# Attention feeding two MLPs: unsplit probabilities, values as fp32 products in column halves

**Profiler page.** One profiled execution on the slowest core, in us unless ns is written; L12 is line 12 of the kernel. 1 busy time (PEld: TensorE's weight loads), 2 busy tenths in 40 slices (PEclk: granted clock), 3 DMA queues, 4 the chain that ended last, 5 costly groups with the idle time before them and its releaser, 6 DMA issues.

```text
span 677.5 us, 12208 instructions
## 1 busy us (share of the span) xinstructions
PE 652.7 (96%) x4692; PEld 622.9 (92%) x4692; DVE 488.1 (72%) x966; ACT 358.6 (53%) x627; POOL 278.6 (41%) x227
## 2 busy tenths in 40 slices
PE   6899999999999998999999999999899999999997
PEld 5698888888898888999999999999899999999996
DVE  3798989998898983783433343335888888888886
ACT  3587878878797885431211122334544454445443
POOL 3878878787887457990000004774200000000000
PEclk8799999999999999999999999999899999999999
DMA  8656474635545003550000001332000010001001
GB/s 243 199 158 136 137 181 120 166 89 159 125 144 136 1 2 125 170 178 26 1 1 0 1 1 63 124 125 94 0 1 1 1 47 0 2 1 48 0 1 47
DMA packets 17626, 51.77 MB, mean 76 GB/s; under 512 B 2208, under 2 KB 3744, under 8 KB 17568
## 3 DMA queue, kind: packets, MB, share of 16 engines
q1 hardware_dynamic: 17568, 51.00, 26.3%
HBM read 32.11 MB, written 2.36 MB: 51 GB/s over the span
## 4 chain that ended last, share of the span: by engine, by line
PE 85%; DVE 6%; DMA 3%; POOL 2%; ACT 1%; issue 1%; SPq 1%; ACTq 0%; DVEq 0%
PE ps L778 28%; PE ps L805 28%; PE ps L723 12%; PE ps L751 11%; PE ps L736 5%; DVE prob L566 3%; DMA q_st<-q_raw 2%; DMA q_raw<-in_q_dram 1%; SPq L253 1%; DVE numer L634 1%; DMA w_raw<-in_w_dram 0%; POOL w_st L367 0%; POOL q_raw L322 0%; POOL prob L353 0%; DVE pT_lo L571 0%
## 5 line engine op out<-in xcount | busy, mean ns | idle before, releaser
L805 PE MATMUL ps<-g_hi,w_st 128*128 128x384 f32 x768 | 212.4, 337 | 6.7 <-DVE x_lo L662 2.8
L778 PE MATMUL ps<-x_hi,w_st 128*128 128x384 f32 x768 | 212.9, 338 | 0.0
L805 PEld LDWEIGHTS ps<-g_hi,w_st 128*128 128x128 f32 x768 | 141.0, 189 | 8.6 <-issue 3.1
L367 POOL TENSOR_TENSOR w_st<-w_raw,w_st 128x512 fp32r<-128x512 f32 x64 | 90.3, 1440 | 134.5 <-ACT w_st L455 134.5
L778 PEld LDWEIGHTS ps<-x_hi,w_st 128*128 128x128 f32 x768 | 140.7, 188 | 0.0
L778 PE MATMUL ps<-x_lo,w_st 128*128 128x384 f32 x384 | 129.9, 338 | 0.0
L805 PE MATMUL ps<-g_lo,w_st 128*128 128x384 f32 x384 | 129.2, 337 | 0.0
L566 DVE TENSOR_SCALAR_CACHE_REDUCE prob<-ps 128x1152 f32<-128x1152 f32 x72 | 97.6, 1356 | 22.9 <-PE ps L723 22.1
L723 PE MATMUL ps<-k_st,q_st 128*128 128x384 f32 x480 | 101.5, 350 | 11.2 <-DVE prob L566 7.8
L353 POOL TENSOR_SCALAR prob<-prob,recip 128x1152 f32<-128x1152 f32 x72 | 88.8, 1233 | 54.0 <-DVE recip L582 53.8
L571 DVE TENSOR_TENSOR pT_lo<-ps,pT_hi 128x640 fp32r<-128x640 f32 (+1 forms) x144 | 106.3, 751 | 2.6 <-ACT pT_hi L433 2.0
(11 more groups left out here) (56 smaller groups left out, 702.5 us busy)
## 6 DMA issues: line engine op xcount, KB each, us to landing
w_raw<-in_w_dram SPq DMA_DIRECT2D x32, 512.0 KB, 3.2
q_st<-q_raw SPq DMA_DIRECT2D x28, 288.0 KB, 4.8
v_raw<-in_v_dram SPq DMA_DIRECT2D x16, 288.0 KB, 4.9
q_raw<-in_q_dram SPq DMA_DIRECT2D x7, 576.0 KB, 4.5
k_raw<-in_k_dram SPq DMA_DIRECT2D x7, 576.0 KB, 6.2
k_st<-k_hi SPq DMA_DIRECT2D x14, 288.0 KB, 3.2
k_st<-k_raw SPq DMA_DIRECT2D x14, 288.0 KB, 4.0
out_dram<-y_out SPq DMA_DIRECT2D x12, 192.0 KB, 2.0
```

The source lines that it names most:

```text
L367: pool.tensor_tensor(w_slot(1, u % NF, c.start, c.stop), w_raw[:, u % NR, c], w_slot(0, u % NF, c.start, c.stop).bitcast(F32), ALU.subtract)\
L778: last = pe.matmul(up_bank(u), w_slot(a, ft, kt * P, kt * P + P), (x_hi, x_lo)[b][:, kt, tokens(bk)], start=(kt == 0 and n == 0), stop=(kt ...
L805: last = pe.matmul(down_bank(dt), w_slot(a, ft, DM + dt * P, DM + dt * P + P), (g_hi, g_lo)[b][:, u % NG, :], start=(ft == 0 and n == 0), ...
```

**Timings so far.**

| | before |
|---|---|
| median of 3 runs | 678.39 us (676.33 to 678.95) |
| profiled execution, its own time | 679.3 us |
| its span | 677.5 us |
| PE busy | 652.7 us (96%) |
| DVE busy | 488.1 us (72%) |
| ACT busy | 358.6 us (53%) |
| POOL busy | 278.6 us (41%) |
| scores, PE (L723) | 101.5 us, 480 products |
| values, PE (L751) | 87.1 + 83.6 us, 576 products |
| high copies, ACT (L433) | 85.2 us, 144 |
| low parts, DVE (L571) | 106.3 us, 144 |

**Computes.**

```python
# q, k, v: (2, 8, 1152, 64) fp32
q_pool = q.reshape(B, H, S // 2, 2, D).mean(axis=3)          # 576 queries a head
scores = matmul(q_pool, k.T) / sqrt(D);  scores -= max(scores)
attn = exp(scores);  attn /= sum(attn) + 1e-9
x = matmul(attn, v)                    # heads side by side: (1152, 512)
h = x @ w_in;  x = max(0.01 * h, h) @ w_out                   # 512 -> 2048 -> 512
h = x @ w_in2; sp = where(h > 20, h, log1p(exp(min(h, 20))))
out = (h * tanh(sp)) @ w_out2
```

**Change tried.**

- The probabilities are copied once, as fp32: the fill of five key blocks by DVE, the fill of four by ACT. `pT_wide` (384 queries of each head, two buffers) and `pT_narrow` (192 of each head) replace `pT_hi` and `pT_lo`.
- The values stay fp32 as loaded (`v_all`, four heads); POOL no longer splits them.
- A value product takes 64 weight columns: head A's go to PSUM partitions 0 to 63 and head B's to 64 to 127, alternating. A pair has two groups (384 and 192 queries of both heads) instead of four, and the sum is split into `x_hi` by ACT and `x_lo` by DVE straight from PSUM.
- The tiles come in the order A, A, A, B, B, B, A, half and half, B; B's queries are rolled by 64 on the host, outside the metric. `k_st` has four slots instead of three, `prob` five instead of four, the DMA order of the values changes, and the first two weight splits of the MLP come in the last pair.

```diff
-    NS, NT = 4, 6
+    NS, KS = 5, 4
+    WIDE, NARROW = 384, 192
-        VALUES = {6: (0, 0, 9, 0), 7: (0, 9, 18, 0), 8: (1, 0, 10, 0), 0: (1, 10, 18, 1), 1: (2, 0, 9, 1),
-                  2: (2, 9, 18, 1), 3: (3, 0, 8, 1), 4: (3, 8, 10, 1), 5: (3, 10, 18, 1)}
+        VALUES = [(0, 0, 2), (0, 2, 3), (0, 3, 5), (0, 5, 6), (0, 6, 8), (0, 8, 9), (1, 0, 3), (1, 3, 6), (1, 6, 9)]
+        LAST_VALUES = [(0, 0, 3), (0, 3, 6), (0, 6, 9), (1, 0, 9)]
+        STEPS = TILES + len(LAST_VALUES)
...
-                act.copy(fill_at(pT_hi, fill), fill_from(fill)).then_inc(hi_done, 1)
+                act.copy(fill_at(fill), fill_from(fill)).then_inc(four_copied, 1)
...
-                dve.tensor_tensor(fill_at(pT_lo, fill), fill_from(fill), fill_at(pT_hi, fill).bitcast(F32),
-                                  ALU.subtract).then_inc(lo_done, 1)
+                dve.tensor_copy(fill_at(fill), fill_from(fill)).then_inc(five_copied, 1)
...
-                dve.tensor_tensor(x_sum[hh * D:hh * D + D, pair % 2, first:first + width], ps[0:D, 7, 0:width],
-                                  pv_low[0:D, 0:width], ALU.add).then_inc(x_added, 1)
+                dve.tensor_tensor(x_lo[:, dt, c:c + width], ps[:, 7, 0:width], x_hi[:, dt, c:c + width].bitcast(F32),
+                                  ALU.subtract).then_inc(x_lo_done, 1)
...
-                for i in range(a, b):
-                    kt, part = divmod(i, 2)
-                    last = pe.matmul(ps[:, 7, 0:width], v_cat[:, head % 4, kt, :, :].rearrange("p a d -> p (a d)"),
-                                     (pT_hi, pT_lo)[part][:, kt, col:col + width], start=(i == 0), stop=(i == 2 * KT - 1))
+                for kt in range(a, b):
+                    for hh in range(2):
+                        moving = pT_narrow[:, kt, hh, :] if g % 2 else pT_wide[:, kt, n % 2, hh, :]
+                        last = pe.matmul(ps[hh * D:hh * D + D, 7, 0:width], v_all[:, (2 * n + hh) % 4, kt, :], moving,
+                                         start=(kt == 0), stop=(kt == KT - 1))
```

More of the change, by code:

```diff
@@ L31, in attention_two_mlps @@
     TILES = NPAIR * PT
-    FILLS = 2 * TILES
-    GROUPS = 4 * NPAIR
+    GROUPS = 2 * NPAIR
     QSCALE = 0.5 / float(D) ** 0.5
@@ L45, in attention_two_mlps @@
     LAG, NU, NG, NR = 3, 4, 5, 3
-    EARLY = 6
+    FIRST_W, EARLY = 2, 7
     EXP20 = 485165195.40979
@@ L77, in attention_two_mlps @@
         k_hi = sb(attn, "k_hi", [P, S])
-        k_st = sb(attn, "k_st", [P, 3, S], F32R)
         q_raw = sb(attn, "q_raw", [P, 2, NQ])
         q_sum = sb(attn, "q_sum", [P, NQ])
+        q_first = sb(attn, "q_first", [P, 2, NQ])
+        k_st = sb(attn, "k_st", [P, KS, S], F32R)
         q_st = sb(attn, "q_st", [P, 2, 2, QW], F32R)
-        v_raw = sb(attn, "v_raw", [P, 2, KT, D])
-        v_cat = sb(attn, "v_cat", [P, 4, KT, 2, D], F32R)
-        q_first = sb(attn, "q_first", [P, 2, NQ])
         prob = sb(attn, "prob", [P, NS, S])
[L86 to L89, removed]
+        v_all = sb(attn, "v_all", [P, 4, KT, D])
+        pT_wide = sb(attn, "pT_wide", [P, KT, 2, 2, WIDE])
+        pT_narrow = sb(attn, "pT_narrow", [P, KT, 2, NARROW])
         attn.close()
@@ L101, in attention_two_mlps @@
         consts, zeroed, ident_zero, ident_ready = sem("consts"), sem("zeroed"), sem("ident_zero"), sem("ident_ready")
-        k_in, q_in, v_in = sem("k_in"), sem("q_in"), [sem("v_in0"), sem("v_in1")]
+        k_in, q_in, v_in = sem("k_in"), sem("q_in"), [sem(f"v_in{j}") for j in range(4)]
         k_twice = [sem(f"k_twice{j}") for j in range(4)]
@@ L110, in attention_two_mlps @@
         qB_sum, qB_hi, qB_lo = sem("qB_sum"), sem("qB_hi"), sem("qB_lo")
-        k_split, q_split, v_split = sem("k_split"), sem("q_split"), sem("v_split")
+        k_split, q_split = sem("k_split"), sem("q_split")
         scores_ready, max_done, exp_done = sem("scores_ready"), sem("max_done"), sem("exp_done")
         sum_guarded, recip_done, norm_done = sem("sum_guarded"), sem("recip_done"), sem("norm_done")
-        p_filled, hi_done, lo_done = sem("p_filled"), sem("hi_done"), sem("lo_done")
-        pv_done, low_copied, x_added = sem("pv_done"), sem("low_copied"), sem("x_added")
+        p_filled, five_copied, four_copied = sem("p_filled"), sem("five_copied"), sem("four_copied")
+        pv_done = sem("pv_done")
         x_hi_done, x_lo_done = sem("x_hi_done"), sem("x_lo_done")
@@ L135, in keys_of, with fill_at, groups_over @@
             return [(0, 5), (5, 4)][fill % 2]
-        def fill_at(pT, fill):
+        def fill_at(fill):
             first, n = keys_of(fill)
-            c = fill // 2 % NT * P
-            return pT[:, first:first + n, c:c + P].rearrange("p t (h n) -> p h t n", h=2)
+            pair, t = divmod(fill // 2, PT)
+            keys = slice(first, first + n)
+            if t < 6:
+                c = t % 3 * P
+                return pT_wide[:, keys, pair % 2, t // 3, c:c + P].rearrange("p t (h n) -> p h t n", h=2)
+            if t == 7:
+                return pT_narrow[:, keys, :, P:P + D].rearrange("p t h n -> p h t n")
+            return pT_narrow[:, keys, (t - 6) // 2, 0:P].rearrange("p t (h n) -> p h t n", h=2)
+        def groups_over(tile):
+            pair, t = divmod(tile, PT)
+            return max(2 * pair - 3, 0) if t < 6 else 2 * pair
         def fill_banks(fill):
@@ L150, in group @@
         def group(g):
[L152 to L160, removed]
-        VALUES = {6: (0, 0, 9, 0), 7: (0, 9, 18, 0), 8: (1, 0, 10, 0), 0: (1, 10, 18, 1), 1: (2, 0, 9, 1),
-                  2: (2, 9, 18, 1), 3: (3, 0, 8, 1), 4: (3, 8, 10, 1), 5: (3, 10, 18, 1)}
+            return g // 2, g % 2 * WIDE, (WIDE, NARROW)[g % 2]
+        VALUES = [(0, 0, 2), (0, 2, 3), (0, 3, 5), (0, 5, 6), (0, 6, 8), (0, 8, 9), (1, 0, 3), (1, 3, 6), (1, 6, 9)]
+        LAST_VALUES = [(0, 0, 3), (0, 3, 6), (0, 6, 9), (1, 0, 9)]
+        STEPS = TILES + len(LAST_VALUES)
         def values_at(step):
-            part = VALUES.get(step % PT)
-            if part is None:
-                return None
[L171 to L174, removed]
+            if step < PT:
+                return None
+            part, a, b = VALUES[step % PT] if step < TILES else LAST_VALUES[step - TILES]
+            return 2 * (min(step, TILES) // PT - 1) + part, a, b
         def group_ended(step):
-            made = values_at(step) if step >= 0 else None
-            return made[0] if made and made[2] == 2 * KT else None
-        STEPS = TILES + 6
+            made = values_at(step) if PT <= step < STEPS else None
+            return made[0] if made and made[2] == KT else None
         FIRST = [slice(0, P), slice(P, NQ)]
@@ L215, in load_v @@
             def load_v(head):
-                if head >= 2:
-                    sp.wait_ge(v_split, 2 * (head - 2) + 2)
-                sp.dma_start(v_raw[:, head % 2, :, :], v[head]).then_inc(v_in[head % 2], 16)
+                if head >= 4:
+                    sp.wait_ge(pv_done, 2 * (head // 2 - 2) + 2)
+                sp.dma_start(v_all[:, head % 4, :, :], v[head]).then_inc(v_in[head % 4], 16)
             def load_k(n):
@@ L236, in move_k @@
             def move_k(n, hh):
-                slot, r = (2 * n + hh) % 3, slice(hh * D, hh * D + D)
+                slot, r = (2 * n + hh) % KS, slice(hh * D, hh * D + D)
                 sp.wait_ge(k_split, 3 * n)
-                used = 2 * n + hh - 3
-                if used >= 0:
-                    sp.wait_ge(scores_ready, PT * (used // 2) + (5 if used % 2 == 0 else PT))
+                if n >= 2:
+                    sp.wait_ge(scores_ready, PT * (n - 2) + (8, PT)[hh])
                 sp.dma_start(k_st[0:D, slot, :].bitcast(F32), k_hi[r, :]).then_inc(k_moved[2 * hh], 16)
@@ L254, in move_q @@
                                      q_raw[hh * D:hh * D + D, :, :]).then_inc(q_moved[2 * hh + half], 16)
-            load_v(0)
-            load_v(1)
             load_q(1)
             load_k(1)
-            load_v(2)
+            for head in range(4):
+                load_v(head)
             for u in range(NR):
@@ L270, in _ @@
                     load_k(n + 2)
-                    load_v(2 * n + 4)
                     load_q(n + 2)
+                if 2 <= n + 1 < NPAIR:
+                    load_v(2 * n + 2)
+                    load_v(2 * n + 3)
             for u in range(NR, 2 * NF):
@@ L301, in first_pair_B @@
                 pool.wait_ge(q_twice[3], 16)
-                pool.tensor_tensor(x_sum[:, 1, :], raw[:, 0, :], raw[:, 1, :], ALU.add).then_inc(qB_sum, 1)
+                pool.tensor_tensor(raw[:, 0, :], raw[:, 0, :], raw[:, 1, :], ALU.add).then_inc(qB_sum, 1)
                 pool.wait_ge(qB_sum, 1)
-                pool.tensor_scalar(q_st[:, 0, 0, c], x_sum[:, 1, :], 1.0, 1.0, ALU.mult, ALU.mult).then_inc(qB_hi, 1)
+                pool.tensor_scalar(q_st[:, 0, 0, c], raw[:, 0, :], 1.0, 1.0, ALU.mult, ALU.mult).then_inc(qB_hi, 1)
                 pool.wait_ge(qB_hi, 1)
```

(160 more changed lines are left out.)

11 lines of the change are left out of this document (removed).

**Forecast.** The prediction took TensorE to set the pace during attention. From 678 us it took 7 for values, added 6 for shape changes and took 8 where TensorE was not full: 669 us, range 655 to 692.

**Outcome.** The kernel now needs 1.5% more time.

The changed kernel takes 688.14 us (685.24 to 688.87, four runs) against 677.64 before: a ratio of 1.0146, 95% interval 1.0115 to 1.0177. It is slower by 10.5 us where 9 us of gain were forecast. The profiled execution is the quickest of the four: 685.24 us, span 683.5 us.

The account below looks back on a forecast made before the run.

Parts of the forecast that it names:

- GpSimd's relief: During attention GpSimd loses the value splits; said to pay where TensorE was not full, with no size of its own.
- 7 or 8 us where TensorE was not full: TensorE's idle time at 17 to 51 and 204 to 271 us: less helper-engine work and a shorter drain save 7 or 8.
- The values: Value products in attention: column halves side by side take 9.3 us a pair instead of 10.2, saving 7 us in all.
- the shape changes: One more array shape change a step, from values back to scores: some 6 us lost over 64 steps.
- The rival that the prediction named: Value products' column halves run one after the other: 8.4 us more a pair, about 740 us; chance one in five.

**Why the prediction was wrong.**

**The main cause was in the diff and was not priced.** The change moved one GpSimd operation, the low part of the next pair's queries, from right behind the high part to the next step, behind the normalising of another tile. From that operation hangs a chain: 1.40 us on GpSimd, 3.3 us in which SyncE issues four copies, 4.2 us until the last lands, and the scores of the next pair. In the changed kernel's trace TensorE waited 7.7 us for it in six pairs, 1.1 us before. With only this operation put back the kernel took 674.3 us instead of 688.1, and 0.7% less than the kernel before: 13.8 us, more than the whole loss of 10.5, hang on it. The prediction asked only what TensorE does per step and whether other engines have less work. It counted GpSimd's relief as a gain, put the order of GpSimd's operations at nothing without a reason, and did not follow it to the DMA behind them. TensorE was busy 50.25 of 51.00 us in the middle of attention before, and the same copy already landed there just as the scores needed it (160.91 us, scores at 161.15); it could only become late.

**"7 or 8 us where TensorE was not full" failed too.** The prediction took TensorE's idle time in the first pair and at the end of attention for room to gain. But in the first pair the granted clock decides. In the profiled execution before, it was half until about 27 us; twelve score products in a row, the doubled tile, stood at 24.21 to 27.58 us, and the steps behind them took 2.78 us instead of 3.75. The new tile order puts the doubled tile three steps later (35.00 to 38.99 us) and the first values as well, and in its profiled execution the clock came up at 38 us. With extra products that filled these steps the clock stayed full up to a wait for the query copy, and the changed kernel took 680.6 us, 7.6 less; the kernel before gained 1.4 us from a filling of its first four tiles. So the gaps hold the clock down, and more so in the changed kernel. That the doubled tile's place sets the moment is not shown: with the same tile order and only the low part put back, the clock was up at 23 us in the profiled execution, ahead of the doubled tile (32.01 us). At the other end the changed kernel's profiled execution lost another 1.7 us behind the last tile, with the clock at half for some 3.4 us behind a wait of 2.30 us for the split of an activation in the first MLP. Even where the clock came up early, with the low part back, the stretch up to the second pair was only 3.3 us shorter than before and that behind the last tile 1.2: 4.5 us of the 7 or 8.

**The values and the shape changes came out near the forecast.** The prediction had a pair's values at 9.3 us instead of 10.2 if the two column halves run side by side, and 6 us in all lost to one more change of array shape a step: 1 us of gain for both. Pairs without a wait for the copy take 28.86 us instead of 29.31, 0.45 less, 3.2 us over seven pairs. In such a pair the value steps take 10.2 us where they took 11.5 (0.2 of it a wait for a row maximum), the score products 12.3 where they took 11.5, and the transposes 6.3 as before. So the values saved 1.3 us a pair where 0.9 was forecast, and the scores lost 0.85 where some 0.75 was. The sum left out what the value steps of before spent beside their products, 1.3 us a pair, and had the new passes at 0.172 us, where they take 0.161 (0.322 a record): a pair's products alone take 9 x 0.64 + 9 x 0.325 = 8.7 us, and each block of them 0.15 us more.

The Trainium skill (TensorEngine Tiling (Array Packing), Key Properties) says that different tiles can load weights and multiply in parallel and that a change of tiling mode drains TensorE. The trace agrees with the first, 7 ns between the halves' starts. With the second it is in line: a block of values takes 0.15 us more than its records, and the six score products behind it 1.24 us instead of 1.13. But six took 1.25 us before as well, behind a wait of 0.21 us (206.33 us), so these 0.11 us are not shown to be the shape's. The four passes that the Trainium skill's page FP8 and Floating Point Precision (TensorE Precision Notes) gives for true fp32 agree: 0.64 us for 384 columns is four times 384 columns at 2.4 GHz.

**The rival that the prediction named did not happen.** It gave one chance in five to column halves that run one after the other; by its own figures that would have cost over 60 us. The halves overlap in every value step of the changed kernel's trace, wide and narrow.

**Like with like.** With GpSimd's three query operations one step early and the first pair filled the changed kernel took 669.2 us; the kernel before, filled, 676.9. So the change proper is worth about 7.7 us, or some 6 if the 3.4 us at half clock that the filled kernel before kept are allowed for (an estimate), and the late copy and the late clock beside it cost 18.9. That 669.2 is so near the forecast of 669 is chance: the forecast priced neither the copy nor any filling, and without the filling the kernel with the low part back took 674.3.

**What stays open.** Putting the low part back gained 13.8 us in the medians, while the waits in the changed kernel's trace are 7.7 us. The two profiled spans differ by 15.6 us: 4.7 up to the second pair, 8.0 between there and the last tile, 2.9 behind it. The 8.0 are the waits. The 4.7 go with the clock, half for 27 us in one and for 10 in the other, though nothing differs in their first steps. The 2.9 do so at least in part: behind the same wait of 2.30 us in the MLP the clock went to half for a while in the changed kernel and stayed full in the other. The ten us around that wait, in this order:

```profile
271.60:281.60 10.00, 7.70 (x39) 7.09 (x34) 7.79 (x10) 5.85 (x9) 7.98 (x6) 0.83 0.30 102
258.93:268.93 10.00, 7.70 (x48) 7.08 (x43) 7.79 (x10) 5.86 (x9) 7.98 (x6) 1.00 0.31 105
```

So the clock differs from one execution to the next, and that has a price: in the two kernels with an early copy and nothing filled, five executions at a mean clock of 0.992 took 669.7 to 670.9 us and nine at 0.980 to 0.985 took 672.9 to 675.7. It is not the whole rest, for at 0.978 the changed kernel took 688.1. The trace is from its quickest execution (685.2 us); whether the waits were longer in the others, and whether they keep the clock down, was not settled.

**What to carry to other kernels.**

When a diff reorders a helper engine's queue, follow each moved operation to the transfer and the first consumer behind it, and compare its finish with that consumer's start in the trace before; one step of delay can cost more than the change brings. When the time is set by a full engine, a shorter step also shortens the time that every transfer has. A first stage that left TensorE with gaps ran at half clock here for 10 to 27 us; moving work out of such a stage can make it longer, and cheap filling products show whether that is so. The same waits left the clock full in one execution and at half in another, so compare several executions before a few us are put down to it.

**What the runs showed of the hardware.**

- An fp32 product with 64 weight columns and 384 moving columns is two records of 0.32 us; two of them in different column halves start within 7 ns of each other and take no longer than one.
- With four products in the order A, A, B, B, the free half's product started at once (13 ns) past three waiting records. With three of each its first record came with A's third, and with nine of each with A's fifteenth: again three records were waiting ahead of it. The group of nine took 5.4 us instead of 3.1.
- Six score products take 1.24 us behind values of 64 columns and 1.13 behind values of 128 columns, the scores' own shape; behind a wait of 0.21 us they took 1.25 even behind values of 128 columns.
- A wait of 2.90 us for a copy stood in a stretch where the clock went to half: the six score products behind it took 2.19 us instead of 1.25. Behind a wait of 2.30 us in the MLP the clock fell in one execution (0.83 over 10 us) and stayed at 1.00 in another.
